# Unread products on TensorE in three waits of the expert index chain, and router logits one group later on four PSUM banks

## What was changed

Three edits, of which the third is made in three places:

1. `router_bank` has a fourth bank, psV, so a tile waits for the subtraction of T - 4 rather than T - 3.
2. `router_logits` of a group is issued one group later: behind T5 for T0 to T2, behind T8, behind T11; the last group follows at once. ACT copies the groups' logits behind T6, T9 and T11 instead of T4, T7 and T10.
3. `idle_products(n)` makes n products of 128 x 416 out of the first expert's weights in `W` into the bank psS 0,0. Nothing reads them, and they wait for nothing and signal nothing. 22 stand behind the logits' transposes and ahead of the wait for `either`, 22 behind the count and rank products and ahead of the first index products, 10 behind the read of the table and ahead of the transposes of the gathered rows.

```diff
--- before.py
+++ after.py
@@ -230,7 +230,7 @@
             return psS[0:4 * E, g // 2, g % 2, 0:GN]
 
         def router_bank(T):
-            return (psT[:, 0], psT[:, 1], psM[:])[T % 3]
+            return (psT[:, 0], psT[:, 1], psM[:], psV[:])[T % 4]
 
         def transposed(j):
             return psT[:, j % 2].rearrange("p (b c n) -> p b c n", b=1, c=DC)
@@ -702,13 +702,13 @@
 
             for T in range(TT):
                 b, t = divmod(T, NT)
-                if T >= 3:
-                    pe.wait_ge(s_rod, T - 2)
+                if T >= 4:
+                    pe.wait_ge(s_rod, T - 3)
                 for c in range(DC):
                     last = nc.tensor.transpose(router_bank(T)[:, c * P:(c + 1) * P],
                                                x_sb[:, t, b * DM + c * P:b * DM + (c + 1) * P], ident[:])
                 last.then_inc(s_rt, 1)
-                if T and T % GT == 0:
+                if T >= 2 * GT - 1 and T % GT == GT - 1:
                     router_logits(T // GT - 1)
             router_logits(GROUPS - 1)
             for T in range(TT):
@@ -717,10 +717,17 @@
                                            ident[0:4 * E, 0:4 * E])
             last.then_inc(s_logit, 1)
 
+            def idle_products(n):
+
+                for i in range(n):
+                    nc.tensor.matmul(psS[:, 0, 0, 0:TM], W[:, 0:P], W[:, P:P + TM], start=True, stop=True)
+
+            idle_products(22)
             pe.wait_ge(s_either, 1)
             flat = either[:].rearrange("p e t -> p (e t)")
             nc.tensor.matmul(psS[:, 1, 1, 0:TT * E], one[:], flat, start=True, stop=True).then_inc(s_count, 1)
             nc.tensor.matmul(psM[:, 0:TT * E], tri[:], flat, start=True, stop=True).then_inc(s_rank, 1)
+            idle_products(22)
             for j in range(2 * TT):
                 if j % (TT // 2) == 0:
                     pe.wait_ge(s_hot, j // (TT // 2) + 2)
@@ -825,6 +832,7 @@
 
             pe.wait_ge(s_table, 2)
             used = pe.value_load(table[0:1, E - 1:E], min_val=E, max_val=TILES)
+            idle_products(10)
             for j in range(JB):
                 pe.wait_ge(s_x0[j], 16)
                 for c in range(DC):
@@ -1248,7 +1256,7 @@
             for s in (s_ys, s_x2a, s_x2hi, s_sig, s_ghi, s_oa, s_out):
                 act.sem_inc(s, LEAD)
             A = nc.scalar.activation
-            logit_after = [GT * g + GT + 1 for g in range(GROUPS - 1)]
+            logit_after = [min(GT * (g + 2), TT - 1) for g in range(GROUPS - 1)]
             for T in range(TT):
                 act.wait_ge(s_rt, T + 1)
                 if T // GT >= 2:
```

## What the kernel has to compute

```
def _attn_ref(q, k, v, proj):                     # 2 x 8 heads, 768 rows, 64 wide
    q_bucket, k_bucket = ...                      # 6 sign bits of q @ proj, k @ proj
    mask = q_bucket[:, :, :, None] == k_bucket[:, :, None, :]
    scores = np.where(mask, scale * q @ k.T, -1e9)
    return softmax(scores) @ v                    # becomes x: 1536 tokens x 512

def _moe_ref(x, w_gate, w_noise, noise, w1, w2):  # 8 experts, 512 -> 1024 -> 512
    noisy_logits = x @ w_gate + np.log1p(np.exp(x @ w_noise)) * noise
    top2 = ...                                    # the two best experts of each token
    top2_w = ...                                  # softmax over their two logits
    out[mask] += top2_w[mask, k, None] * (np.maximum(x[mask] @ w1[e], 0.0) @ w2[e])

def _moe2_ref(x, w_in, w_out):                    # 512 -> 2048 -> 512
    h = x @ w_in
    return (h * (1.0 / (1.0 + np.exp(-1.702 * h)))) @ w_out
```

## Where the time went without the edit

| | |
|---|---|
| median of three timed runs | 979.61 us (979.21 to 980.17) |
| profiled execution | 978.34 us, span 976.6 us |
| PE busy | 884.1 us, 91% of the span |
| DVE, ACT, POOL busy | 402.6, 402.8, 315.0 us |
| mean granted clock of TensorE | 0.962 of full |

### One profiled run, no edit

One profiled execution on the slowest core, in us unless ns is written; L12 is line 12 of the kernel. 1 busy time (PEld: TensorE's weight loads), 2 busy tenths in 40 slices (PEclk: granted clock), 3 DMA queues, 4 the chain that ended last, 5 costly groups with the idle time before them and its releaser, 6 DMA issues.

```text
span 976.6 us, 13334 instructions
## 1 busy us (share of the span) xinstructions
PE 884.1 (91%) x4910; PEld 770.6 (79%) x4910; DVE 402.6 (41%) x746; ACT 402.8 (41%) x687; POOL 315.0 (32%) x199
## 2 busy tenths in 40 slices
PE   3799999999997399999999999994699999999997
PEld 3566676676664289999999999994598999999996
DVE  4577776676864612222222222211443333333222
ACT  1566676667573223343443444411233323332222
POOL 1222020000330035655655646697971010000000
PEclk8799999999999679999999999997799999999999
DMA  7445633652323023556556555464421010000000
GB/s 164 111 116 147 168 73 95 168 125 63 93 87 109 1 74 110 190 155 184 178 159 183 166 171 173 149 200 156 140 87 44 32 43 21 32 0 0 33 1 33
DMA packets 66778, 103.34 MB, mean 106 GB/s; under 512 B 31676, under 2 KB 33724, under 8 KB 66716
## 3 DMA queue, kind: packets, MB, share of 16 engines
q1 hardware_dynamic: 55216, 76.65, 28.3%
q0 software_dynamic: 4480, 13.11, 4.5%
q10 hardware_dynamic: 7020, 12.78, 3.6%
HBM read 64.57 MB, written 19.07 MB: 86 GB/s over the span
## 4 chain that ended last, share of the span: by engine, by line
PE 82%; DVE 7%; ACT 3%; issue 3%; DMA 2%; SPq 2%; POOL 1%; ACTq 0%; DVEq 0%; POOLq 0%
PE psS L763 15%; PE psS L861 14%; PE psS L876 9%; PE psS L781 7%; PE psV L656 6%; PE psT L642 5%; PE psS L631 5%; PE psV L876 5%; PE psV L781 4%; PE psM L781 4%; DVE W L930 2%; PE psM L618 2%; PE psT L794 1%; ACT probT L1232 1%; PE psM L613 1%
## 5 line engine op out<-in xcount | busy, mean ns | idle before, releaser
L480 POOL TENSOR_TENSOR W<-staged,W 128x1024 fp32r<-128x1024 f32 x80 | 191.9, 2401 | 120.8 <-ACT W L1292 116.1
L763 PE MATMUL psS<-xT_hi,W 128*128 128x416 f32 x512 | 144.0, 363 | 0.8 <-DVE xT_lo L1105 0.8
L861 PE MATMUL psS<-x2T_hi,W 128*128 (+1 forms) x512 | 133.7, 342 | 1.6 <-DVE x2T_lo L1172 1.6
L1223 ACT ACTIVATE prob<-psS,exp_arg 128x768 f32<-128x768 f32 x96 | 95.5, 995 | 38.2 <-DVE exp_arg L939 38.0
L936 DVE TENSOR_REDUCE neg_max<-psS 128x1 f32<-128x768 f32 x96 | 91.5, 953 | 45.6 <-PE psS L631 44.8
L631 PE MATMUL psS<-W 128*128 128x384 f32 x384 | 93.9, 368 | 11.7 <-DMA W<-k_hi 9.6
L1232 ACT ACTIVATE probT<-psT 128x768 f32<-128x768 f32 x96 | 78.1, 813 | 57.8 <-PE psT L642 56.4
L1111 DVE SCALAR_TENSOR_TENSOR hT_lo<-psS,hT_hi 128x416 fp32r<-128x416 f32 x64 | 37.9, 592 | 152.6 <-ACT hT_hi L1285 144.2
L861 PEld LDWEIGHTS psS<-x2T_hi,W 128*128 128x128 f32 x512 | 94.2, 190 | 6.8 <-issue 2.0
L763 PEld LDWEIGHTS psS<-xT_hi,W 128*128 128x128 f32 x512 | 94.2, 191 | 2.3 <-issue 1.1
L631 PEld LDWEIGHTS psS<-W 128*128 128x128 f32 x384 | 65.1, 194 | 39.1 <-issue 34.4
(11 more groups left out here) (215 smaller groups left out, 1375.5 us busy)
## 6 DMA issues: line engine op xcount, KB each, us to landing
staged<-in_moe_w SPq DMA_DIRECT2D x64, 512.0 KB
ys_dram<-x_sb ACTq DMA_DIRECT2D x60, 208.0 KB
W<-q_hi SPq DMA_DIRECT2D x32, 192.0 KB, 3.4
W<-k_hi SPq DMA_DIRECT2D x32, 192.0 KB, 3.7
staged<-in_moe_w_in SPq DMA_DIRECT2D x8, 512.0 KB
staged<-in_moe_w_out SPq DMA_DIRECT2D x8, 512.0 KB
q_raw<-in_q SPq DMA_DIRECT2D x16, 192.0 KB, 4.0
k_raw<-in_k SPq DMA_DIRECT2D x16, 192.0 KB, 3.7
```

The costliest lines, as they stand in the source:

```text
L480: nc.gpsimd.tensor_tensor(W[:, at + BLOCK:at + BLOCK + CH], staged[:, n % 2], W[:, at:at + CH].bitcast(F32), ALU.subtract).then_inc(s_spli ...
L763: mm = nc.tensor.matmul(psS[:, 0, f % 2, 0:TM], W[:, at:at + P], x[:, t % 2, c], start=c == 0 and n == 0, stop=c == DC - 1 and n == 2)
L861: mm = nc.tensor.matmul(psS[:, 0, f % 2, 0:GN], W[:, at:at + P], x[:, bass.ds(buf + c * GN, GN)], start=c == 0 and n == 0, stop=c == DC - ...
L1223: nc.scalar.activation(prob[:, o, :].rearrange("p (a c) -> p a c", a=2), psS[:, o, :, 0:HALF], ACT.Exp, bias=exp_arg[:, o, 0:1], scale=exp ...
```

## Expected

Bound: the serial stretch between attention and experts, with TensorE's router waits and low clock. 5.5 (router) + 0.5 (unread products) = 6.0 us off the profiled 978.34 gives 972.3; plus 1.3, 973.6 us; range 968.8 to 975.4.

## Measured

The edit saved 0.74% of the run time.

The changed kernel took 973.01 us (median of 4 runs, 971.93 to 973.83); the kernel before, run beside it on the same chip, 979.89 us (4 runs, 979.21 to 981.8). The ratio is 0.9926, 95% interval 0.9909 to 0.9944. Forecast were 973.6 us and a range of 968.8 to 975.4. The profiled execution of after took 973.35 us, its span is 971.6 us against 976.6.

A forecast was written before the change was run, and what follows sets the result against it.

The forecast's parts named there:

- Term 1: Router: four waits (5.5 us) fall to about 1, last logits at 312.8 instead of 318.35, 5.5 us less.
- The first block: 22 unread products behind the logit transposes: 4.1 us at full clock, slack 2.9 us, cost nothing.
- D: Rival, slower: clock low from the first gap, unread products the bound; 981.4 where the router gives nothing; chance 0.02.
- The second block: 22 unread products before the index products: 4.1 us at full clock; 7.5 at the low one, 0.7 late.
- The index products: Two groups of 24: first gains 1.3 us in A, 0.6 in B; second takes 2.1 in A, 4.3 in B.
- A: Rival: clock stays full to the first expert, 4.6 us beside the router's 5.5, 969.5 us; chance 0.28.
- B: Likeliest: clock low from within first index products into or behind the ten; expert 1.8 us late, net 0.5 gained; chance 0.60.
- The ten: Ten unread products before the gathered rows' transposes, on TensorE's path: 1.9 us at full clock, 3.4 at the low one.
- term 2: The unread products between router and first expert: net 0.5 us gained, between 1.0 lost and 2.5 gained.
- Rival C: Router gives only 3.9 us, as each group's logits still wait for ACT; 975.2 us; chance 0.08.
- The 1.3 us put on: Added because the timed median, 979.61, stood above the profiled execution; read as run-to-run differences in the clock's return.

The follow-up runs named there:

- e10: The kernel before with the later logits alone, on three banks and without unread products: 974.96 us, beside 980.52 for the kernel before.
- e9: The kernel before with the fourth bank alone, logits where they were, no unread products: 981.14 us, beside 980.52 for the kernel before.
- e0: The changed kernel again, unaltered, run beside the first series of experiments: 972.77 us, ratio 0.9937.
- e11: The changed kernel once more, unaltered, run beside the third series of experiments: 974.06 us, ratio 0.9934.
- e6: The changed kernel with 56, 14, 6 and 6 more unread products in the waits before the last stage: 969.75 us, ratio 0.9907.
- e1: The changed kernel without any unread products, keeping the fourth bank and the later logits: 974.44 us, ratio 0.9936.
- e2: The kernel before with the three blocks of unread products (22, 22, 10), router as before: 979.2 us, ratio 0.9991.
- e7: e3 with one more unread product behind every second index product of both groups: 972.75 us, ratio 0.9934.
- e8: e3's blocks, products among the index products, 12 ahead of the gathered rows, table read late, e6's block: 967.38 us, ratio 0.9859.
- e3: The changed kernel with blocks of 36 and 34 instead of 22 and 22, and ten more between the index product groups: 972.91 us, ratio 0.9932.
- e4: The changed kernel without the ten unread products behind the table's read: 973.88 us, ratio 0.9934.

## Review

### Why the prediction held, step by step

- **Term 1, 5.5 us off the router: right, and for the reason given.** 5.4 us from start to last logits, the four waits down to 0.7 (forecast about 1), the last logits at 313.23 (312.8, of which 0.3 is attention's later end), DVE's reduction at 315.83 (315.4). e10 and e9 show that the order does it. The forecast left open how the term splits between bank and order; nearly all of it is the order.
- **The first block free: right in cost, wrong in "the clock is full there".** It cost nothing in the changed kernel, but in after the clock fell in the wait of 2.8 us behind it, and in e0 0.7 us behind that wait. I had given D alone a clock that is low from this gap on.
- **The second block**: forecast 4.1 us at full clock, 7.5 at the low one, 0.7 late. It took 5.63 us, low at first and then full, ended at 328.87 and so ahead of the one-hot blocks. The price of 0.7 was not paid; it would have been with the clock low throughout.
- **The index products**: the first 24 ran at full clock for most of their 2.88 us and waited for the one-hot blocks, so here A's working held, not B's 0.6 us. The fourth transfer of the gather starts at 338.03 instead of 344.50:

```profile
338.03 0.98 POOL L521 DMA_INDIRECT x_sb<-x_dram,gather_i  x1 [0.30 <-issue]
```

  That is 42.51 us behind the stage's start before and 35.75 now, 6.76 less; 5.41 is the router's, 1.35 the clock's (A: 1.3). The second 24 took 4.34 us, as B says.
- **The ten**: forecast 3.4 us, at the path's cost; measured 340.48 to 344.10, 3.6 us. They began 1.3 us earlier than the router's share, where B had 0.7 (346.94 less 346.2), but 14 of the 16 transposes behind them ran at the low clock (344.10 to 347.88 with the wait behind them, 3.78 us; before, 346.94 to 350.77, 3.83), where B had more than half of them full. The term that was mis-sized is the clock's return: B had it 4.3 us behind the first of the ten (350.5 less 346.2), and it was 6.0 in after, 3.5 in e0 and 4.7 in e11. So the expert, forecast 1.8 us late, is 2.2 late (48.78 - 5.41 = 43.37, against 45.60). Full clock in its 24 products gave back 2.3, as forecast.
- **Net of term 2**: forecast 0.5. In after's own trace it is 0.1: 2.2 lost, 2.3 given back. The local distances of after, e0, e11 and e6, which have the same products in this stretch, are 50.18, 48.99, 50.03 and 49.07, mean 49.6; e1, without them, has 50.39 in its one profile. That would be 0.8 us, but e10, without them too and with a router 0.4 longer, has 49.81, and the medians (0.9936 for e1, 0.9926, 0.9937 and 0.9934 for the changed kernel) can't tell it from nothing. That the unread products bring anything in this kernel is not shown; what is shown is that alone they bring nothing (e2).
- **Case A against B**: B, in four profiles of four (e6 has the same products in this stretch); in all but e11 there is a second low stretch, around the wait for `either`, that B did not have. I gave A 0.28, and no execution in the traces came near it. What A needed, a full clock through the index products, is there only with large products among them (e7, e8). The Trainium skill's page "TensorE: Matmul & The Clock Gate", section "Why this matters for your kernels", asks for no long idle gap between bursts of matmuls if the throughput is not to drop. By that rule e3, with no wait over 0.31 us ahead of the drop, should have held the clock, and after's wait of 2.76 us lies within its bound too; the traces disagree, and they decide.
- **Rival C** (3.9 us in the router) is refuted by e10 and by after's one wait. **D** (slower) was not the changed kernel's way. Its place was right, the ten at the low clock ahead of the transposes. Its price is not confirmed: e2, where the router gives nothing, should have been 1.8 us slower than before (981.4 against 979.6) and was not slower at all in the medians (0.9991, up to 1.001), and its second block ran at full clock (329.81 to 334.19), not 0.7 late.
- **The 1.3 us put on** because the median of before stood above its profiled execution: not confirmed. The profiled execution of after is 0.3 us above its median. In the first series the kernel before ran from 975.73 to 983.45 over 20 runs. I had read that as the clock's return at the expert. The traces show two more places that vary: the router's start (301.99 to 304.66 over the profiles; it is latest, 304.06 and 304.66, in e1 and e4, whose clock rose last in attention, at 42.1 and 41.6, and between the others the two don't go together), and the landing of the write of `ys_dram` (4.0 to 5.7 us). Without the 1.3 the forecast would have been 972.3, 0.7 under the median instead of 0.6 over it. The offset wasn't needed, and its reason was only argued. So the closeness of 973.6 to 973.01 is in part luck: 6.0 us off were forecast, the two profiled executions are 5.0 apart and the two medians 6.9.

### What to carry to other kernels

Where an engine transposes a tile and then multiplies with what two other engines make of it, issue the multiplications one group later: here that alone gave 5 of 5.4 us, while a fourth buffer in the old order gave nothing. Work made up to keep a clock has to be judged where the clock is lost: fill the gaps first, see in the granted clock which stretch still drops it, and mind small products: here they kept the engine busy without keeping its clock. Such filler paid where a full clock met dense work on the chain (the last stage, 2.6 us in the medians); in the index chain it paid nothing that can be told until no stretch dropped the clock any more (e8), and of that a part was lost at the next transfer.

### What the runs showed of the hardware that was not expected

- The clock fell to its 1.2 GHz level behind 24 back-to-back products of 104 x 32 columns that followed 6.6 us of dense large ones (e3, at 334.2, 0.8 us behind them, with large products already running again). With one 128 x 416 product behind every second of them it stayed at 2.4 GHz (e7).
- Around a wait of 2.8 us between two dense blocks the clock fell in some executions (in after within it, at 322.6; in e0 0.7 us behind it, at 323.6) and not in another of the same kernel (e11). It also fell 1.1 and 0.9 us behind a wait of 1.9 us (e2 at 320.3, e9 at 320.1).
- A DVE subtraction of 128 x 384 took 0.56 us or 2.5 to 2.7 us in the same kernel (e6: 690.40 and 697.59). GpSimd worked beside it both times, and what decides stays open.
